# Mixture-of-experts kernel on one core: the branch into the first expert hinted and moved, weights, tokens and outputs spread over an expert's steps

**Profiler page.** How to read it: one execution, slowest core, us unless ns; L and a number is a source line. 1 busy time by engine, 2 the same in 40 slices (tenths; PEclk the granted TensorE clock), 3 DMA queues, 4 the chain that set the end, 5 groups by cost and what they waited for, 6 DMA issues and landing times.

```text
span 419.8 us, 7911 instructions
## 1 busy us (share of the span) xinstructions
PE 402.7 (96%) x2957; PEld 383.9 (91%) x2957; DVE 248.5 (59%) x545; ACT 215.1 (51%) x462; POOL 179.4 (43%) x172
## 2 busy tenths in 40 slices
PE   8999999999999999999999999599999999989994
PEld 4999999999999999999999996279999999879994
DVE  5976777644588554567545655348864568765321
ACT  3637666365453364452443332038765587974531
POOL 3856334403040302010369100526684858983642
PEclk9999999999999999999999998869999999999998
DMA  7999922414040410000460405464778287773010
GB/s 216 369 338 341 315 84 88 144 47 119 28 144 0 144 47 2 2 1 2 133 190 4 149 2 172 96 182 144 206 214 238 61 235 233 240 229 80 3 49 21
DMA packets 22396, 55.75 MB, mean 133 GB/s; under 512 B 3268, under 2 KB 8070, under 8 KB 22348
## 3 DMA queue, kind: packets, MB, share of 16 engines
q1 hardware_dynamic: 18732, 47.78, 36.7%
q0 software_dynamic: 2304, 5.77, 5.3%
q10 hardware_dynamic: 1312, 1.52, 1.0%
HBM read 49.25 MB, written 7.91 MB: 136 GB/s over the span
## 4 chain that ended last, share of the span: by engine, by line
PE 89%; DVE 5%; ACT 2%; another core or an unknown queue 2%; issue 1%; POOL 1%; POOLq 0%; ACTq 0%
PE bank L1318 21%; PE bank L1327 11%; PE bank L1305 9%; PE bank L1306 9%; PE bank L1307 9%; PE bank L1216 5%; PE bank L1309 4%; PE bank L1308 4%; PE bank L1169 3%; PE bank L1199 2%; PE bank L1387 2%; PE bank L1430 2%; PE bank L1257 2%; PE bank L1185 2%; DVE w1l L853 1%
## 5 line engine op out<-in xcount | busy, mean ns | idle before, releaser
L756 ACT ACTIVATE tt<-bank 128x384 f32<-128x384 f32 x64 | 31.3, 488 | 74.4 <-PE bank L1309 72.3
L1058 DVE TENSOR_TENSOR g<-bank,tt 128x384 f32<-128x384 f32 x64 | 35.6, 557 | 49.4 <-ACT tt L756 49.2
L1088 DVE SCALAR_TENSOR_TENSOR gl<-bank,gh 128x384 fp32r<-128x384 f32 x64 | 35.6, 556 | 39.7 <-ACT gh L781 37.3
L1072 DVE TENSOR_TENSOR gl<-g,gh 128x384 fp32r<-128x384 f32 x64 | 41.2, 643 | 29.3 <-ACT gh L764 29.1
L1318 PE MATMUL bank<-woh,gh 128*128 128x320 f32 x189 | 58.0, 317 | 0.2 <-ACT gh L764 0.2
L1318 PE MATMUL bank<-wol,gh 128*128 128x320 f32 x189 | 56.4, 308 | 0.0
L513 POOL TENSOR_TENSOR w2l<-w2r,w2h 128x640 fp32r<-128x640 f32 x28 | 43.7, 1571 | 28.0 <-ACT w2h L629 27.9
L764 ACT ACTIVATE gh<-g 128x384 fp32r<-128x384 f32 x64 | 33.5, 523 | 37.6 <-DVE g L1058 36.8
L561 POOL DMA_INDIRECT xg<-xd,idg x24 | 27.3, 1137 | 46.6 <-DVE idg L1108 30.7
L781 ACT ACTIVATE gh<-bank 128x384 fp32r<-128x384 f32 x64 | 31.5, 493 | 30.2 <-PE bank L1309 25.1
L1305 PE MATMUL bank<-xh,wih 128*128 128x384 f32 x124 | 44.7, 361 | 0.0
(11 more groups left out here) (233 smaller groups left out, 1031.0 us busy)
## 6 DMA issues: line engine op xcount, KB each, us to landing
w1r<-in_w SPq DMA_DIRECT2D x32, 384.0 KB, 4.7
w2r<-in_w SPq DMA_DIRECT2D x32, 320.0 KB, 3.5
qkt<-in_qk SPq DMA_DIRECT2D x12, 416.0 KB
ee<-gsc SPq DMA_DIRECT2D x9, 512.0 KB, 6.2
nat<-in_nat SPq DMA_DIRECT2D x12, 372.0 KB, 6.6
wir<-in_w_in SPq DMA_DIRECT2D x4, 768.0 KB, 13.0
wor<-in_w_out SPq DMA_DIRECT2D x4, 640.0 KB, 14.1
nat<-in_nat SPq DMA_DIRECT2D x12, 160.0 KB, 5.2
```

The source lines that it names most:

```text
L756: a.activation(tt[m % 2][:], ps_h[m % 2][:, 0:TM], ACT.Copy, scale=0.01).then_inc(s_t, 1)
L1058: ve.tensor_tensor(g[m % 2][:], ps_h[m % 2][:, 0:TM], tt[m % 2][:], ALU.max).then_inc(s_g, 1)
L1072: ve.tensor_tensor(gl[m % 3][:], g[m % 2][:], gh[m % 3][:].bitcast(F32), ALU.subtract)\
L1088: ve.scalar_tensor_tensor(gl[m % 3][:], ps_h[m % 2][:, 0:TM], 0.0, gh[m % 3][:].bitcast(F32), ALU.max, ALU.subtract).then_inc(s_gl, 1)
```

**Starting point.**

| | us |
|---|---|
| median of 3 runs | 421.79 (420.17 to 424.08) |
| the profiled execution | 421.65 |
| its span in the trace | 419.8 |
| PE busy | 402.7 (96%) |
| DVE, ACT, POOL busy | 248.5, 215.1, 179.4 |

**Computes.**

```python
attn_out = _attn_ref(q, k, v, i_gate, f_gate, o_gate)   # recurrent attention, 2 x 8 heads x 768 x 40
x = attn_out.transpose(0, 2, 1, 3).reshape(1536, 320)
h = x @ w_in; x = np.maximum(0.01 * h, h) @ w_out        # 320 -> 2048 -> 320
logits = x @ w_gate                                      # 8 experts, capacity 384 tokens each
expert_idx = np.argmax(logits, axis=1)
gate_w = softmax(logits)[arange, expert_idx]
# tokens of an expert in order, up to 384; the others give zero
h = np.maximum(disp @ w1[e], 0.0)                        # 320 -> 1024
y = h @ w2[e]                                            # 1024 -> 320
out[i] = gate_w[i] * y[expert_idx[i], pos[i]]
```

**Change tried.** Four parts, cut to the core below.

1. The counts of e0 and e1 are read into registers, and the branch hint for e0 is given (`announce`), before the last five of ten keep_warm. The parts of `first_steps` that all counts share (`h_first` of sub-tile 0, the transposes of sub-tiles 1 and 2) now stand before the branch. What stays behind it for one sub-tile is a small matmul that raises s_h by 2, six keep_warm, and the transpose of e1's first sub-tile. The branch is an unconditional jump to `first_expert`, the block right behind, which compares and jumps with the hints. The programs lie in the order 1, 2, 3.
2. VectorE does `x_lo` of e0's first sub-tile before it waits for the gate table.
3. Within an expert's eight steps: w1 pieces are split at f = 0, 2, 4, 6 and w2 pieces at f = 1, 3, 5, 7 (before: w1 at 0 to 3, w2 at 4 to 7); next tokens at f = 1, 3, 5 (before 2, 4, 5); outputs at f = 2, 4, 6 (before 6, 6, 7; the last expert unchanged); GpSimd takes gathers, then in turn a piece of w2l and a scatter.
4. SyncE loads w1 and w2 of e2 to e7 in turn, each piece when the last of its kind has landed (before: four of w1, then four of w2).

```diff
-                return NPM + e * NPE + f if e < E and f < NPE else None
+                return NPM + e * NPE + f // 2 if e < E and f % 2 == 0 else None
...
-                return NPM + e * NPE + f - NPE if e < E and f >= NPE else None
+                return NPM + e * NPE + f // 2 if e < E and f % 2 == 1 else None
...
-        XE_AT = {2: 0, 4: 1, 5: 2}
+        XE_AT = {1: 0, 3: 1, 5: 2}
+        YO_AT = {2: (0,), 4: (1,), 6: (2,)}
+        YO_LAST_AT = {2: (0, 1), 3: (2,)}
...
             def load_w1(e, q):
                 fs = slice(2 * q, 2 * q + 2)
-                if q >= 2:
+                if e == 1 and q >= 2:
                     sp.wait_ge(*w_in_piece(NPM + e * NPE + q - 2)[3])
+                elif e != 1 and q >= 1:
+                    sp.wait_ge(*w_in_piece(NPM + e * NPE + q - 1)[3])
...
-                for q in range(NPE):
-                    load_w1(e, q)
                 if e == 1:
+                    for q in range(NPE):
+                        load_w1(e, q)
                     sp.wait_ge(s_h, M2)
-                for q in range(NPE):
-                    load_w2(e, q)
+                    for q in range(NPE):
+                        load_w2(e, q)
+                else:
+                    for q in range(NPE):
+                        load_w1(e, q)
+                        load_w2(e, q)
...
             for e in range(E):
                 if e + 2 < E:
                     gather(e + 2)
-                if e + 1 < E:
-                    for q in range(NPE - 1):
+                for q in range(NPE):
+                    if e + 1 < E:
                         w_out_lo(NPM + (e + 1) * NPE + q)
-                if e >= 1:
-                    scatter(e - 1)
-                if e + 1 < E:
-                    w_out_lo(NPM + (e + 2) * NPE - 1)
+                    if e >= 1 and q < SUB:
+                        pool.wait_ge(s_yo, (e - 1) * SUB + q + 1)
+                        scatter_rows(e - 1, q)
...
-                    if f == (6 if e < E - 1 else 2) and e > 0:
-                        expert_evac(e - 1, (0, 1))
-                    if f == (7 if e < E - 1 else 3) and e > 0:
-                        expert_evac(e - 1, (2,))
+                    if e > 0:
+                        expert_evac(e - 1, (YO_AT if e < E - 1 else YO_LAST_AT).get(f, ()))
...
                     gate_parts(NTM - 1)
+                    x_lo(xeh[0], xel[0], ps_xe[0], 0, NCH + 1)
                     dve.wait_ge(s_gtab, 1)
...
-                    for s in range(SUB):
+                    for s in range(1, SUB):
                         x_lo(xeh[0], xel[0], ps_xe[s % 2], s, NCH + s + 1)
...
             table(NTM - 1)
-            keep_warm(ps_acc[1], 10)
+            keep_warm(ps_acc[1], 5)
+            one, few = P + 1, 2 * P + 1
...
+            def announce(tokens):
+                with pe.If_lt(tokens, one):
+                    to_one = pe.mark_branch_hint_location()
+                with pe.Else():
+                    with pe.If_lt(tokens, few):
+                        to_few = pe.mark_branch_hint_location()
+                    with pe.Else():
+                        to_many = pe.mark_branch_hint_location()
+                return to_one, to_few, to_many
+
+            pe.wait_ge(s_id, 1)
+            held = [ctx.enter_context(pe.register(f"tokens_of_expert{e}")) for e in range(E)]
+            for e in range(2):
+                pe.reg_load(held[e], cnt[0:1, e:e + 1])
+            hints = announce(held[0])
+            keep_warm(ps_acc[1], 5)
             transpose_xe(0, 0)
...
             last.then_inc(s_gtab, 1)
             keep_warm(ps_acc[1], 3)
-            pe.wait_ge(s_id, 1)
...
+            h_first(0, (0,))
+            transpose_xe(0, 1)
+            h_first(1, (0,))
+            transpose_xe(0, 2)
...
             def first_steps(nt):
-                h_first(0, (0,), nt == 1)
                 if nt == 1:
-                    h_first(1, (0,), True)
-                transpose_xe(0, 1)
-                if nt > 1:
-                    h_first(1, (0,))
+                    mm(ps_acc[1][:, 0:P], onesb[:], onesb[:], start=True, stop=True).then_inc(s_h, 2)
+                    keep_warm(ps_acc[1], 6)
                 else:
-                    keep_warm(ps_acc[1], 2)
-                transpose_xe(0, 2)
-                keep_warm(ps_acc[1], 6 if nt == 1 else 3)
-                if nt > 1:
+                    keep_warm(ps_acc[1], 3)
                     rest = tuple(range(1, nt))
                     h_first(0, rest, True)
                     h_first(1, rest, True)
+                transpose_xe(1, 0)
...
                     acc_step(m - 2, nt)
+                    f = (m - M2) % FE
+                    if f in XE_AT and e + 2 < E:
+                        transpose_xe(e + 2, XE_AT[f])
...
-            pe.br_lt(held[0], one, program(0, 1), "first_has_more")
-            with nc.body("first_has_more", valid_engines=pe_only):
-                pe.br_lt(held[0], few, program(0, 2), program(0, 3))
+            pe.br("first_expert")
+            with nc.body("first_expert", valid_engines=pe_only):
+                with pe.If_lt(held[0], one):
+                    pe.br(program(0, 1)).branch_hint(hints[0])
+                with pe.Else():
+                    with pe.If_lt(held[0], few):
+                        pe.br(program(0, 2)).branch_hint(hints[1])
+                    with pe.Else():
+                        pe.br(program(0, 3)).branch_hint(hints[2])
             for e in range(E):
-                for nt in (2, 3, 1):
+                for nt in (1, 2, 3):
```

36 lines of the change are left out of this document (12 added, 24 removed).

**Forecast.** It took the 5.42 us PE hole ahead of e0's `h_first`, its clock effect and small waits as all that could pay: 421.65 - 8.6 - 0.25 + 0.9 - 1.1 = 412.6 us, own range 410.5 to 415, reaching to 417.5.

**Effect.** Change in run time: -1.3%.

| | us |
|---|---|
| before, median of 20 runs on the same chip | 422.88 (419.30 to 425.54) |
| after, median of 20 runs | 419.11 (413.95 to 429.04, and one of 561.29) |
| ratio after to before, 95% interval | 0.9866 (0.9834 to 0.9897) |
| profiled execution before: time, span | 421.65, 419.8 |
| profiled execution after: time, span | 416.87, 415.1 |

The change makes the kernel 1.3% faster where 2.1% was forecast. The ratio, here and in the experiments, leaves out the executions in a slower state (9 of the 20 of after), while the medians are of all of them; those alone give 0.991. The profiled execution is 4.8 us shorter; the sum said 9.05.

A forecast was written before the change was run, and what follows sets the result against it.

The forecast's parts named there:

- The head, -8.6: Start to e0's step f2: with the branch hidden, that step starts at 272.6 for 281.25, saving 8.6 us.
- -7.0: Head's gain in us if the gate table's semaphore is again 4 us late: e0 f2 at 274.2.
- Rival 2: Branch into e0: despite the hint it takes 5.50 us again; head gains 2.4, total 418.8 us; chance 0.10.
- e0, +0.9: In e0, GpSimd is behind with gathers and w2l, stretching a w1l, so gl of f3 comes late: 0.9 us lost.
- -0.25 for the moved transpose: Step e0 f2: the transpose of e1's first sub-tile moves into the head under the gl chain, saving 0.25 us.
- rival 3: Head: table's semaphore is late (414.2 us), or the clock falls there, +3.4 us (416.0); chance 0.18 together.
- Spreading, -1.1 in e4 and e5: One-sub-tile experts e4, e5: evening out VectorE's work removes parts of two gl waits, 1.1 us net of 2.2.
- My own count, 13.8 us of GpSimd against 11.7 of steps: Per one-sub-tile expert: GpSimd's gathers, scatters and w2l take 13.8 us, PE's eight steps and three transposes 11.7.
- for two- and three-sub-tile experts nothing moves: Larger experts: their extra sub-tiles of matmuls cover the same ScalarE and VectorE work, so no time changes there.
- Rival 1: VectorE and GpSimd lock: eleven stretched w1l cost up to 12 us, total 424, or 418 at half; chance 0.12.
- Its sign for it: Sign of a wrong forecast: w1l of e0, e4, e5 over 1.5 us in more than three of twelve.
- Faster by over 1%: Whole kernel: time under 417.6 us, chance 0.78, of which 0.60 for the likeliest case, 412.6 us.

The follow-up runs named there:

- e2_spread: Kernel before with the spreading alone, its head and unhinted far branch unchanged: 430.8 us, ratio to before 1.022.
- e4_nohint: Kernel after without the hint for e0's first branch, the near target kept: 431.4 us in its one run.
- e8_poolold: Kernel after with only GpSimd's order of before put back (three w2l, three scatters, the last w2l): 429.8 us, ratio to before 1.015.
- e1_head: Kernel after with all of the spreading undone, only the new head kept: 416.3 us, ratio to before 0.981.
- e5_order: Kernel after with its hint, but programs in the order two, three, one (far target): one run, total time not given, first branch 1.73 us.
- e12_lay_half: Kernel after, spreading included, with programs laid out as in e9_layout and each w2l in two halves: 422.2 us, ratio to before 0.997.
- e10_head_lay_half: e9_layout (no spreading) with each w2l as two instructions over half of the columns: 413.6 us, ratio to before 0.981.
- e6_place: Kernel before with programs in the order one, two, three and the first branch as jump and If, no hint: 415.9 us, ratio to before 0.983.
- e3_nolock: Kernel after with w2l of e1 to e7 filled with zeros by memset instead of subtracted: 413.9 us, ratio to before 0.978.
- e9_layout: e1_head with e0's one-sub-tile program first, e1 to e7 as in before, e0's other two programs last: 414.5 us, ratio to before 0.981.
- e7_gathers: Kernel after with each GpSimd gather issued behind a w2l piece instead of all ahead of the first: 423.4 us, ratio to before 1.001.

**Why the prediction was right in its head and wrong in its sum.**

**The head, -8.6: right, step by step.** Forecast and measured: five keep_warm to 263.9 and 264.0; PE idle 0.6 and 0.34; transposes of sub-tile 0 end at 266.6 and 266.57; `h_first` at 268.1 and 267.92; x_lo of sub-tile 0 ends 268.0 and 267.86; sequencer at the branch 269.8 and 269.5; e0 f2 272.6 and 272.61. The table's copy at 267.90 was not late, which the -8.6 needed (late, it was -7.0). The reason given for that, that only the branch could have held it, does not stand: in e2_spread it was on time beside a branch of 5.70 us. So this step came true, and its argument is not shown. Alone, the head is 0.981 (0.975 to 0.987), and 2.04% is the 8.6 us.

**Rival 2 (the hint doesn't hold)** did not come, though for another reason than I gave: with a near target a hint isn't needed (e4_nohint). The Trainium skill ("Runtime: NRT & Kernel Launch", Instruction fetch mechanics) says that a taken branch to a target out of the fetched window has to wait for its fetch; 0.19 us near and 5.50 to 5.70 us far agree. The hinted far branch took 1.73 us.

**e0, +0.9: right, and then the clock on top.** The wait was 1.15 us, for the very pair that the prediction named (w1l at 275, w2l behind the gathers). Its price can be read alone: e4_nohint and e8_poolold have the same stretched w1l (2.82 us) and the same wait of 1.15 us, the clock stayed at 1.00, and e0 f2 to e1 f0 took 10.15 us, 0.89 more than before. In after it took 13.15: the other 3.0 us are the half clock. The forecast stopped at the wait. e1_head, without it, took 9.3 at full clock. (The -0.25 for the moved transpose can't be read apart from this.)

**The clock: the step that failed.** I took the clock's risk only in the stretch of the head (rival 3, +3.4), and argued from one case, e5 before, that a wait of 1.6 us leaves it at 1.00. From the wait ahead of `h_first` of e0 to the last matmul, the fourteen traces hold 34 PE waits of over 0.9 us and 14 falls of the clock, and every fall lies within such a wait or under 2 us behind it: 1.15 us in after, 1.71 in e1_head, 1.61 in e5_order, 1.89 in e12_lay_half, 4.19 in e8_poolold. e10_head_lay_half, which has no such wait, has no fall. But 20 of the waits left the clock at 1.00: 1.15 us in e4_nohint's e0, 1.64 in after's e4, 2.32 in e6_place's e6. Once down, it stayed down for 3.4 to 30.7 us. The same wait in the same code can go either way: the 1.15 us of e0 brought a fall in after and none in e4_nohint and e8_poolold, and a wait of 1.45 us near 41 us, in code that no kernel here changes, brought one in e4_nohint and none in e3_nolock and e9_layout (1.46 us). What decides it is not shown. So such a wait costs its own length or less and, in 14 of 34 cases, up to half of such a stretch besides, 1.7 to 15 us; the sum needed a term for it in each one-sub-tile expert. The runs show it too: of one and the same kernel after, those at 414 to 417 us had a mean granted clock of 0.984 to 0.996, those at 424 to 429 of 0.954 to 0.975.

**Spreading, -1.1 in e4 and e5: wrong in e4, and in the sign of the whole.** e5 gave 1.7 us, all of its wait of 1.6 (the new one, 0.38, is small). In e4 the forecast said that w1l and w2l "just about miss one another, unless GpSimd is behind", and then let GpSimd be behind in e0 and e5 only. It was behind in e4: its w2l came out behind three gathers at 348.74, 0.3 us into a w1l, which took 2.73 us, and PE waited 1.6. My own count, 13.8 us of GpSimd against 11.7 of steps, held for e4 as for e5. (A smaller slip: of the five stretched w1l of before only four met the w2l behind the scatters; the one at 292.91, 1.77 us, met the last of three w2l on end in e0.) Together -0.33 for -1.1. And "for two- and three-sub-tile experts nothing moves" failed in e1: 15.5 us in e2_spread and e5_order for 14.7, with no wait of over 0.5 us on the sequencer. In the runs spreading costs 2.2% without the head (e2_spread), 1.7% with the head laid out anew (e10 against e12), and in the change itself the ratios are 0.987 with it and 0.981 without (e1_head), with intervals that overlap. The sign is shown, the size in the change itself is not settled between these.

**Rival 1 (the lock decides)** is thereby half of the truth. Its sign for it, a w1l over 1.5 us in more than three of the twelve of e0, e4 and e5, came (2.82, 2.73, 1.70, 2.34), while e4 and e5 together stayed under 27.8. Its time at half of the price, 418, is near the measured 419.1, but the way there is by the clock, not by eleven exposed pieces. Zeros in place of w2l bring 0.9% (e3_nolock). The Trainium skill ("SBUF — State Buffer", SBUF: two separate sides) gives the shared port pair to whichever instruction starts first. The blocking agrees with 5.42 us behind three w2l; who goes first does not, by the records: at 351.35, 348.43, 345.58 and 274.98 the w1l had started 0.07 to 0.45 us earlier than the w2l that it then waited for. GpSimd's times in a trace are rough, and in each of these a gather was still running on it; whether that matters was not tried.

**Not in the sum: PE's sequencer.** Waits on "issue" of 1.05 and 1.17 us in after (before: 0.30 and 0.76), 2.6 to 2.9 in e3_nolock, e7_gathers and e8_poolold, all some steps behind a branch into another expert. With e1's program for two sub-tiles right behind e0's for one there is none over 0.5 us from e0 f2 on (e9, e10, e12; nor in e5_order and e2_spread), so the order one, two, three, which makes the first branch short, goes with such waits in e1. It is not all of e1's +1.28: e12_lay_half, without the wait, takes 15.9 us there too. I had moved code in the sum only for the branch that it was moved for. What makes the largest of them, 2.9 us, is open.

**Range and chances.** The forecast was made against 421.65, and the profiled execution of after, 416.87, lies between its own range (to 415) and the 417.5 up to which it reached; so does the ratio times 421.79, 416.1. The median of all 20 runs, 419.1, lies 1.6 us above. Faster by over 1% was the likeliest, and came (the ratio's interval ends at 0.990). The time is nearest to rival 3's with half clock (416.0): its price of 3.4 us was about right, its place was not. And there was luck in it: the 1.2 us behind the last matmul, which no step forecast, paid back what e1 had lost. The sum was short of a cost that follows from its own rivals taken together: a collision, the wait behind it, and the clock behind that. I had put them side by side as separate cases.
